# Moving the next batch's maxima, shifts and exponentials to the end of a batch, and normalising kv in PSUM

**Trace summary.** One profiled execution on the slowest core, in us unless ns is written; L12 is line 12 of the kernel. 1 busy time (PEld: TensorE's weight loads), 2 busy tenths in 40 slices (PEclk: granted clock), 3 DMA queues, 4 the chain that ended last, 5 costly groups with the idle time before them and its releaser, 6 DMA issues.

```text
span 1028.6 us, 16010 instructions
## 1 busy us (share of the span) xinstructions
PE 952.0 (93%) x6652; PEld 923.5 (90%) x6652; DVE 641.5 (62%) x941; ACT 375.8 (37%) x552; POOL 351.7 (34%) x224
## 2 busy tenths in 40 slices
PE   5759979979899799799799998999999999999998
PEld 4649979879799699799799998999999999999998
DVE  7874674764765756747634769765656565656560
ACT  3442342342342432423422535343434343434341
POOL 4454353443433443534520413322222222222230
PEclk8779989989989899899899998999999999999999
DMA  9703405205115025042021240102020202020001
GB/s 300 244 6 102 145 12 141 94 25 176 47 38 186 24 53 194 11 105 86 11 78 47 88 158 6 56 22 75 19 79 15 82 12 82 12 82 12 36 13 57
DMA packets 49911, 77.92 MB, mean 76 GB/s; under 512 B 4272, under 2 KB 22704, under 8 KB 48944
## 3 DMA queue, kind: packets, MB, share of 16 engines
q1 hardware_dynamic: 45232, 67.48, 20.8%
q10 hardware_dynamic: 4608, 9.44, 2.4%
HBM read 56.97 MB, written 18.89 MB: 74 GB/s over the span
## 4 chain that ended last, share of the span: by engine, by line
PE 78%; DVE 10%; POOL 4%; ACT 3%; issue 3%; DMA 0%; ACTq 0%; POOLq 0%; DVEq 0%
PE psum L417 68%; PE psum L409 4%; PE psum L475 3%; POOL plain_arena L1365 2%; DVE split_arena L1088 2%; PE psum L556 1%; PE psum L451 1%; DVE plain_arena L1018 1%; DVE plain_arena L1160 1%; ACT L764 1%; POOL plain_arena L1372 1%; DVE split_arena L1179 1%; DVE split_arena L1079 1%; ACT plain_arena L764 1%; POOL plain_arena L1401 1%
## 5 line engine op out<-in xcount | busy, mean ns | idle before, releaser
L417 PE MATMUL psum<-split_arena 128*128 128x288 f32 x5568 | 777.3, 301 | 58.4 <-ACT plain_arena L764 43.0
L417 PEld LDWEIGHTS psum<-split_arena 128*128 128x128 f32 x5568 | 763.1, 193 | 66.1 <-ACT plain_arena L764 46.3
L1452 POOL TENSOR_TENSOR plain_arena<-plain_arena 128x576 f32<-128x576 f32 x64 | 107.6, 1681 | 294.5 <-ACT plain_arena L930 294.5
L1302 DVE TENSOR_SCALAR plain_arena<-plain_arena 128x576 f32<-128x576 f32 x64 | 39.9, 623 | 113.7 <-ACT plain_arena L924 113.7
L1307 DVE SCALAR_TENSOR_TENSOR plain_arena<-plain_arena 128x576 f32<-128x576 f32 x64 | 97.1, 1517 | 2.2
L409 PE MATMUL psum<-split_arena 128*128 128x512 f32 x384 | 95.6, 400 | 0.1
L1401 POOL TENSOR_TENSOR plain_arena<-plain_arena 128x576 f32<-128x576 f32 x32 | 47.5, 1484 | 132.8 <-DVE plain_arena L1143 132.8
L409 PEld LDWEIGHTS psum<-split_arena 128*128 128x128 f32 x384 | 72.0, 193 | 14.4 <-DVE split_arena L1079 0.4
L924 ACT ACTIVATE plain_arena<-psum 128x576 f32<-128x576 f32 x64 | 41.4, 649 | 93.9 <-PE psum L417 59.3
L1360 POOL TENSOR_TENSOR plain_arena<-plain_arena 128x1024 f32<-128x1024 f32 (+1 forms) x24 | 39.3, 1653 | 87.0 <-DVE plain_arena L1010 87.0
L930 ACT ACTIVATE plain_arena<-plain_arena 128x576 f32<-128x576 f32 x64 | 43.7, 682 | 51.4 <-DVE split_arena L1312 44.7
(11 more groups left out here) (77 smaller groups left out, 813.8 us busy)
## 6 DMA issues: line engine op xcount, KB each, us to landing
x_dram<-plain_arena ACTq DMA_DIRECT2D x32, 288.0 KB, 2.1
plain_arena<-x_dram SPq DMA_DIRECT2D x8, 1152.0 KB, 5.6
outT<-plain_arena SPq DMA_DIRECT2D x32, 288.0 KB, 2.1
plain_arena<-in_v SPq DMA_DIRECT2D x32, 256.0 KB, 3.2
plain_arena<-in_kT SPq DMA_DIRECT2D x7, 1152.0 KB, 9.2
plain_arena<-in_k SPq DMA_DIRECT2D x7, 1024.0 KB, 5.6
plain_arena<-in_q SPq DMA_DIRECT2D x7, 1024.0 KB, 5.9
plain_arena<-in_w_in SPq DMA_DIRECT2D x8, 512.0 KB, 5.5
```

The source lines that it names most:

```text
L417: mm = e.matmul(out[:, h, 0:NH], stat[s], mov[m][:, h * NH:(h + 1) * NH], start=first and n == 0, stop=last and n == 2, skip_group_check=True)
L1452: e.tensor_tensor(gt[:, f % 2, :], gt[:, f % 2, :], hp[:, f % 2, 1:T + 1], ALU.mult).then_inc(hg_full, 1)
```

**Old kernel.**

| | before |
|---|---|
| time, median of 2 (range) | 1030.32 us (1028.55 to 1032.1) |
| profiled execution: its time / its span | 1030.43 / 1028.6 us |
| mean granted TensorE clock | 0.96 |
| PE busy | 952.0 us (93%) |
| DVE busy | 641.5 us (62%) |
| ACT busy | 375.8 us (37%) |
| POOL busy | 351.7 us (34%) |
| chain that ended last | PE 78%, DVE 10%, POOL 4%, ACT 3%, issue 3% |

**Reference program.**

```python
q_s = np.exp(q - np.max(q, axis=-1, keepdims=True))
q_s = q_s / (np.sum(q_s, axis=-1, keepdims=True) + 1e-09)
k_s = np.exp(k - np.max(k, axis=2, keepdims=True))
k_s = k_s / (np.sum(k_s, axis=2, keepdims=True) + 1e-09)
kv = np.einsum('bhsd,bhse->bhde', k_s, v)
x = np.einsum('bhsd,bhde->bhse', q_s, kv)        # to (B, S, 512)
...
h = gelu_tanh(x @ w_in)
u, v = (h[..., :d_ff // 2], h[..., d_ff // 2:])
v_n = (v - mu) / np.sqrt(var + 1e-06) * g_ln
v_s = np.einsum('ts,bsd->btd', w_sg, v_n) + b_sg[None, :, None]
x = x + (u * v_s) @ w_out
...
```

**Modification.** At the end of `body` stand now `max_q(n, 0..2)`, `sub_q(n, 0..2)`, `sub_k(n, 0..2)` and all exponentials of batch n, those of k between the stores of x1. The start of `body` keeps only the sums and scalings of q. The tail copy `lo_x_tail` goes from VectorE to ScalarE. kv is multiplied by its reciprocal sums in place in PSUM, the buffer `kvn` goes, and with it the wait for `kv_lo`. The splits of w_in go from VectorE to GpSimd, those of w_out and of one third of w_sg from GpSimd to VectorE. For batch 1 the shift of k is done by VectorE (`sub_second_k`), and for batch 0 the raw sums of q go to PSUM.

```diff
--- before.py
+++ after.py
...
         psum_row = psum[:, :, :].rearrange("p a n -> p (a n)")
         k_raw = [psum_row[:, 2 * d * BANK:2 * d * BANK + T] for d in range(DT)]
         kmax_bank = psum[:, 1, :]
+        qsum_first = psum[:, 0, 0:NJ * NT]
         q_banks = [psum[:, 7, :], psum[:, 6, :]]
         x_banks, x_banks_odd = psum[:, 6:8, :], psum[:, 2:4, :]
         y_sets = [psum[:, 4:6, :], psum[:, 6:8, :]]
...
                 for h in HALVES:
                     at = slice(h * HD, (h + 1) * HD)
                     e.wait_ge(kv_norm, 2 * b + h + 1)
-                    e.activation(kv[0][at, :, at], kvn[at, :, :], ACT.Identity).then_inc(kv_hi, 1)
+                    e.activation(kv[0][at, :, at].rearrange("p (a b) n -> p a b n", a=2), kv_sums[at, :, :, at],
+                                 ACT.Identity).then_inc(kv_hi, 1)
 
             def hi_x(b, d):
                 e.wait_ge(x_done, b * DT + d + 1)
...
                     e.wait_ge(o_done, b * DT)
                 e.wait_ge(x_hi, b * DT + DT)
                 e.activation(x_tail[:, :, 0:TAIL], xT[0][:, :, TF:T], ACT.Identity).then_inc(x_tail_hi, 1)
+
+            def lo_x_tail(b):
+                e.wait_ge(x_lo, b * DT + DT)
+                e.activation(x_tail[:, :, TAIL:P], xT[1][:, :, TF:T], ACT.Identity).then_inc(x_tail_lo, 1)
 
             def gelu_v(b, u):
                 t, n, rows = UNITS[u][0], len(UNITS[u]), rows_of(u)
...
 
                 hi_x(m, DT - 2)
                 if start:
-                    exp_q(a, 0)
-                elif a is not None:
-                    exp_q(a, 1)
+                    for u in range(NU):
+                        exp_q(a, u)
                 hi_x(m, DT - 1)
                 hi_x_tail(m)
+                lo_x_tail(m)
                 if start:
-                    exp_k(a, 0)
                     hi_late(W_SG, w_sg_raw, w_sg_hi[1], 1)
-                    exp_q(a, 1)
-                if a is not None:
-                    exp_q(a, 2)
-                    exp_k(a, 1)
-                    exp_k(a, 2)
-                if start:
+                    hi_late(W_OUT, w_out_raw, w_out_hi, 0)
                     hi_late(W_OUT, w_out_raw, w_out_hi, 1)
+                    for u in range(NU):
+                        exp_k(a, u)
                 gelu_v(m, 0)
                 gelu_v(m, 1)
                 copy_tail(m)
...
                         hi_w2(5)
                 if n is not None:
                     exp_q(n, 0)
-                    exp_k(n, 0)
+                    exp_q(n, 1)
                 if a is None:
                     e.wait_ge(sg_done, B * FT)
                     hi_w2(W2_LATE)
...
                     if a is not None and d >= 2:
                         hi_x(a, d - 2)
                     store_x1(m, d)
+                    if n is not None and d >= 1:
+                        exp_k(n, d - 1)
                     if a is None and d == 1:
                         hi_x2(0)
+                if n is not None:
+                    exp_q(n, 2)
 
             first_attention()
             body(0, 1, 2)
...
                 t, n, rows = UNITS[u][0], len(UNITS[u]), rows_of(u)
                 c = 6 * b + 2 * u
                 cols = slice(t * NT, (t + n) * NT)
+                raw = qsum_first if b == 0 else qsum
                 e.wait_ge(q_exp, b * NU + u + 1)
-                e.tensor_reduce(qsum[0:rows, cols], qs[0:rows, t:t + n, :].rearrange("p a (h c) -> p (a h) c", c=HD),
+                e.tensor_reduce(raw[0:rows, cols], qs[0:rows, t:t + n, :].rearrange("p a (h c) -> p (a h) c", c=HD),
                                 X, ALU.add).then_inc(q_chain, 1)
                 e.wait_ge(q_chain, c + 1)
-                e.tensor_scalar(qsum[0:rows, cols], qsum[0:rows, cols], EPS_SOFTMAX, None,
+                e.tensor_scalar(qsum[0:rows, cols], raw[0:rows, cols], EPS_SOFTMAX, None,
                                 ALU.add).then_inc(q_chain, 1)
                 e.wait_ge(q_chain, c + 2)
                 e.reciprocal(qrec[0:rows, cols], qsum[0:rows, cols]).then_inc(q_rec, 1)
...
                 e.wait_ge(k_spread, 1)
                 e.tensor_tensor(kn[0:rows, t:t + n, :], kn[0:rows, t:t + n, :],
                                 kmax_bank[0:rows, :].unsqueeze(1).to_broadcast([rows, n, D]), ALU.add).then_inc(k_sub, 1)
+
+            def sub_second_k(u):
+                t, n, rows = UNITS[u][0], len(UNITS[u]), rows_of(u)
+                e.wait_ge(kmax_in, 16)
+                e.wait_ge(k_in, 32)
+                e.tensor_tensor(kn[0:rows, t:t + n, :], kn[0:rows, t:t + n, :],
+                                kmax_all[0:rows, :].unsqueeze(1).to_broadcast([rows, n, D]), ALU.add).then_inc(k_sub, 1)
 
             def max_k(b, half):
 
...
                 e.wait_ge(k_chain, 2 * b + 1)
                 e.reciprocal(krec, ksum).then_inc(k_chain, 1)
                 e.wait_ge(k_chain, 2 * b + 2)
-                if not (isinstance(b, int) and b == 0):
-                    e.wait_ge(kv_lo, 2 * b)
                 for h in HALVES:
                     at = slice(h * HD, (h + 1) * HD)
                     scale = krec[at, :].rearrange("p (a b) -> p a b", a=2).unsqueeze(3).to_broadcast([HD, 2, 2, HD])
-                    e.tensor_tensor(kvn[at, :, :].rearrange("p (a b) n -> p a b n", a=2), kv_sums[at, :, :, at], scale,
-                                    ALU.mult).then_inc(kv_norm, 1)
+                    e.tensor_tensor(kv_sums[at, :, :, at], kv_sums[at, :, :, at], scale, ALU.mult).then_inc(kv_norm, 1)
 
             def lo_kv(b):
                 for h in HALVES:
                     at = slice(h * HD, (h + 1) * HD)
                     e.wait_ge(kv_hi, 2 * b + h + 1)
-                    e.tensor_tensor(kv[1][at, :, at], kvn[at, :, :], f32(kv[0][at, :, at]),
+                    e.tensor_tensor(kv[1][at, :, at].rearrange("p (a b) n -> p a b n", a=2), kv_sums[at, :, :, at],
+                                    f32(kv[0][at, :, at]).rearrange("p (a b) n -> p a b n", a=2),
                                     ALU.subtract).then_inc(kv_lo, 1)
 
             def lo_x(b, d):
...
                                 f32(xT[0][:, d, :]).rearrange("p (a b) -> p a b", a=2),
                                 ALU.subtract).then_inc(x_lo, 1)
 
-
-            def lo_x_tail(b):
-                if not (isinstance(b, int) and b == 0):
-                    e.wait_ge(o_done, b * DT)
-                e.wait_ge(x_lo, b * DT + DT)
-                e.tensor_copy(x_tail[:, :, TAIL:P], xT[1][:, :, TF:T]).then_inc(x_tail_lo, 1)
 
             def moments(b, u):
 
...
                     e.tensor_tensor(x2[1][:, d, :], xr2[:, d, :], f32(x2[0][:, d, :]),
                                     ALU.subtract).then_inc(x2_lo, 1)
 
-            def lo_w(d):
-                src, hi, lo, place = W_IN[d]
-                e.wait_ge(w_hi, d + 1)
-                e.tensor_tensor(lo, place, f32(hi), ALU.subtract).then_inc(w_lo, 1)
+            def lo_w_out(n):
+                src, hi, lo, place = W_OUT[n]
+                e.wait_ge(w_out_hi, n + 1)
+                e.tensor_tensor(lo, place, f32(hi), ALU.subtract).then_inc(w_out_lo, 1)
 
             def lo_w_sg(n):
                 src, hi, lo, place = W_SG[n]
...
                 sum_q(0, 0)
                 sum_q(0, 1)
                 sum_q(0, 2)
+                lo_q(0, 0)
                 finish_kv(0)
-                lo_q(0, 0)
+                lo_q(0, 1)
                 lo_kv(0)
-                lo_q(0, 1)
-                lo_w(0)
                 lo_q(0, 2)
                 lo_q(0, 3)
                 lo_q(0, 4)
                 max_k(1, 0)
                 lo_x(0, 0)
-                lo_w(1)
                 lo_x(0, 1)
                 max_k(1, 1)
-                lo_w(2)
+                lo_w_sg(0)
+                lo_w_sg(2)
                 max_q(1, 0)
-                lo_w(3)
-                lo_w_sg(2)
+                max_q(1, 1)
+                max_q(1, 2)
 
             def body(m, a, n):
 
...
                     if a is not None:
                         lo_q(a, j)
 
-                lo_x(m, DT - 2)
                 if a is not None and not start:
                     sum_q(a, 0)
-                lo_x(m, DT - 1)
-                lo_x_tail(m)
+                lo_x(m, DT - 2)
                 if start:
-                    max_q(a, 1)
-                    max_q(a, 2)
                     sum_q(a, 0)
-                    lo_w_sg(1)
                 if a is not None:
                     sum_q(a, 1)
+                lo_x(m, DT - 1)
+                if a is not None:
                     sum_q(a, 2)
+                if start:
+                    for u in range(NU):
+                        sub_second_k(u)
+                    lo_w_sg(1)
+                    lo_w_out(0)
+                    lo_w_out(1)
                 moments(m, 0)
                 tile(0)
                 sum_tail(m)
...
                 lo_g(m, FT - 1)
                 if n is not None:
```

(35 more changed lines are left out.)

**Predicted.** TensorE was taken to set the pace (952 us busy in 1028.6). 1030 less 57 for waits and slow restarts plus 9 for new waits gave 982; a few us for additions that wait for two operations made it 986, range 968 to 1020.

**Effect.** Run time went down by 3.9%.

The changed kernel takes 990.67 us (median of 2, 990.60 to 990.74) against 1030.32: ratio 0.9609, 95% interval 0.9576 to 0.9643, so 39.65 us or 3.9% faster. The prediction was 986 us, range 968 to 1020.

The account below looks back on a forecast made before the run.

Parts of the forecast that it names:

- The waits go: First activation of v, seven batches: TensorE's seven waits, 43.0 us in all, vanish; with slow restarts 57 us at most.
- Each stall costs 2 us more in slow matmuls: After each wait for v's first activation, TensorE's matmuls run slowly, costing some 2 us more, seven times.
- What comes back at a batch's end: End of six batches: VectorE's additions, held up by GpSimd, cause 1 to 2 us of new waits each, some 9 in all.
- the prediction's sum of 982: Whole kernel: 1030 - 57 + 9 = 982 us, before a few us allowed for additions that wait for two operations.
- the exponentials between the evictions: End of six batches: three exponentials added between the evictions, named without a size of their own.
- The start: Batch 0: its wait for v's first activation, one of the seven, goes with some 2 us of slow matmuls.
- VectorE's lighter load: VectorE, ahead of v's first activation: it loses the weight splits and the cast in line there; no size given.
- The strongest way to the other side: Batch ends: VectorE shut out for GpSimd's whole row, TensorE waits 7 us six times, 1035 us; slower by over 2%: 0.05.

**Why the prediction was right, and which of its terms was mis-sized.**

**The main cause.** Before the change the first GELU of v stood on ScalarE behind the exponentials of the next batch, which waited for GpSimd's shifts, which stood between its scalings of q. TensorE waited for it in each of seven batches, 43.0 us in all. With only the maxima, shifts and exponentials of batches 2 to 7 moved to the end of the batch before, and nothing else changed, the kernel took 1003.44 us against 1030.43: 27.0 of the measured 39.65 us. The six waits of about 5.5 us were gone, and a batch took 67.2 to 67.6 us where it had taken 71.6.

**The waits go: right in batches 1 to 6.** The prediction said that the seven waits for the first GELU of v would vanish. In the changed kernel the second activation ends while TensorE is still at the tail's matmuls. In batch 0 a wait of 3.4 us was left, of 9.9.

**Each stall costs 2 us more in slow matmuls: right.** Before, 20 matmuls after such a wait took 4.94 us; in the changed kernel 24 took 3.35 us in the same place. After a wait of 5.52 us TensorE resumed at 284.34 us, and the granted clock was 0.50, the level of 1.2 GHz, up to 288 us and 1.00, that of 2.4 GHz, from 289 us on. From 135 to 275 us the granted clock rose from 0.95 to 1.00:

```profile
135.00:275.00 140.00, 128.05 (x876) 0.95 0.29 91
```

```profile
135.00:275.00 140.00, 134.33 (x935) 1.00 0.29 91
```

Before comes first; the columns are the window, its length, PE's busy time and matmuls, its granted clock, the DMA share and GB/s.
**What comes back at a batch's end: mis-sized, and by a longer line.** The prediction had an addition on VectorE, held up by GpSimd, keep an output tile from TensorE, and put this at 1 to 2 us in each of six batches, 9 us in all. It took 7.5 us off a batch, 5.5 of waiting and 2 of slow matmuls; only 4.5 were gained, so 3.0 came back net, 18 us in six batches. With 18 in place of 9 the prediction's sum of 982 becomes 991, and 990.67 was measured. In full it was 3.6 us a batch, as a wait of 0.5 for an addition went too and the slow matmuls had cost 2.1. The new waits show 2.8 of it: 2.15 for the evictions of x, 0.39 for an addition, 0.28 for the tail's activation; the other 0.8 is in TensorE's busy time, which fell by 1.3 us a batch (65.6 to 64.3) and not by 2.1. The matmuls behind a short wait took a little longer, as six of them 1.06 us instead of 0.95, though the granted clock there was 1.00.

So the kind of wait that the prediction described came to 0.39 us a batch, and the larger one was not priced: it named the exponentials between the evictions but gave them no term. An addition was held for 1.41 us by GpSimd's shifts. ScalarE, which sends the sum off when the addition is done, then ran an exponential of k, 1.06 us, ahead of the eviction that TensorE needed. With the shifts of k narrowed to 16 of 512 columns the hold was 0.66 us and a batch became 1.4 us shorter and the kernel took 981.05 us, 9.6 less; with the exponentials of k behind the evictions, and nothing left out, a batch became 1.0 us shorter and the kernel took 984.50 us, 6.2 less. The two together were not tried.

**The start: about the predicted size, by luck.** The prediction gave it about 12 us, the wait of 9.9 and its slow matmuls, and 12.8 were gained. But 3.4 us of that wait stayed, with 1.5 of its 2 us of slow matmuls, so the predicted term gave 7 us. The other 5.8 came from ahead of it: TensorE's other waits there are 3.1 us shorter, and the same 172 matmuls took 37.3 us instead of 40.0, at a mean granted clock of 0.88 instead of 0.79. The prediction credited VectorE's lighter load without a size and gave kv's place no worth. With the weight splits back in their old places the changed kernel took 996.92 us (+6.25); with kv normalised into SBUF again, 994.69 us (+4.0, of which 2.9 at the start). In both a VectorE operation was held up by GpSimd's splits. What is left of the 12.8 us was not taken apart: the shift of k for batch 1 on VectorE and the raw sums of q in PSUM had no run of their own, and neither had the two old places together.

**The strongest way to the other side did not come.** For a kernel of 1035 us the prediction had VectorE shut out until GpSimd's whole row ended, 7 us a batch. At the batch's end the first addition got in ahead of the first shift of k and took 0.76 us, the second addition got in between the first two shifts and took 2.17. Each of the two shifts took 2.9 us instead of 2.4, the difference being the addition that went first.

**What to carry to other kernels.**

Work for a later stage belongs where no engine has a result in line behind it that the bottleneck engine waits for. When moving it, add up the whole line in the new place, the operation that is held up and what the next engine runs before it gets to its own part. Beside a busy GpSimd, give VectorE's urgent subtractions an operand in PSUM, or a place away from GpSimd's rows. A part that looks costly in the old line (here a cast, which when moved alone made six waits 1.45 us shorter) can be worth next to nothing once the line is gone.

**What the runs showed of the hardware.**

A VectorE operation with two SBUF inputs is held while GpSimd runs one that reads SBUF, and one with a PSUM operand isn't: kv's subtractions took 6.60 us and 0.86 us beside the same splits. The Trainium skill says the same in "SBUF — State Buffer", section "SBUF: two separate sides": the ports that VectorE and GpSimd share are an exclusive lock that covers a VectorE instruction with two SBUF inputs, held for the whole instruction, and the second to start blocks. The traces agree for a single GpSimd operation: an addition that met the end of a shift of k took 1.30 us instead of 0.76. The cast of x's tail, with one input, was held too: 2.47 us beside a shift of k, 0.29 us without one. For a row of GpSimd operations the traces differ among themselves, so who comes next isn't settled by who waited longer. At the start a subtraction issued at 25.04 us was passed by two further splits of 2.3 us each; at a batch's end an addition got in after the shift that it had met. What makes the difference was not tried and stays open.
